# Attention's loop over pairs of heads, written out with constant waits on every engine

**Profiler page.** The page is one execution under the profiler, slowest core; times in us unless marked ns, Lnnn a source line. Parts: engine busy times, 40 slices in busy tenths (PEclk is TensorE's granted clock), DMA queues, the critical chain, the costliest instruction groups (busy, mean ns, idle before and its releaser), DMA issues.

```text
span 1016.5 us, 27755 instructions
## 1 busy us (share of the span) xinstructions
PE 983.2 (97%) x10129; PEld 856.9 (84%) x10130; DVE 773.8 (76%) x1197; ACT 419.4 (41%) x830; POOL 201.6 (20%) x192
## 2 busy tenths in 40 slices
PE   6888999999999999999999999999999999999997
PEld 2357888888888999999999999888888888888996
DVE  8998999999958378574664799786777787767674
ACT  7975666666636365353532433211221122112211
POOL 1035665555404112221210000010010001000101
PEclk9979999999999999999999999999999999999999
DMA  4883867677327656234221800030110001000100
GB/s 152 304 298 147 282 204 285 189 250 252 117 55 263 229 179 219 96 116 157 72 76 57 288 2 1 1 97 1 42 41 0 0 31 42 1 1 1 42 1 32
DMA packets 66560, 117.46 MB, mean 116 GB/s; under 512 B 27120, under 2 KB 36384, under 8 KB 64464
## 3 DMA queue, kind: packets, MB, share of 16 engines
q1 hardware_dynamic: 62480, 103.45, 30.0%
q0 software_dynamic: 4032, 13.37, 3.8%
HBM read 91.41 MB, written 25.40 MB: 115 GB/s over the span
## 4 chain that ended last, share of the span: by engine, by line
PE 88%; issue 1%; DVE 1%; ACT 1%; DMA 0%; POOL 0%; DVEq 0%; POOLq 0%; ACTq 0%
PE psum L1831 29%; PE psum L1839 14%; PE psum L1316 11%; PE psum L1325 11%; PE psum L593 9%; PE psum L465 9%; PE psum L607 2%; PE psum L1302 1%; PE psum L909 1%; DVE f_eg L1784 0%; ACT a_pr L701 0%; PE psum L1365 0%; DMA e_xin<-x_tokens,r_idx 0%; ACT a_ot L728 0%; PE psum L929 0%
## 5 line engine op out<-in xcount | busy, mean ns | idle before, releaser
L1784 DVE RECIPROCAL f_eg<-f_eg 128x512 f32<-128x512 f32 (+1 forms) x60 | 181.5, 3026 | 0.0
L1750 ACT ACTIVATE f_eg<-psum 128x512 f32<-128x512 f32 (+1 forms) x60 | 33.4, 556 | 317.0 <-PE psum L1831 317.0
L1831 PE MATMUL psum<-f_x,f_ghi 128*128 128x384 f32 (+2 forms) x480 | 138.1, 368 | 0.4 <-DVE f_x L1643 0.4
L1831 PE MATMUL psum<-f_x,f_vhi 128*128 128x384 f32 (+2 forms) x480 | 137.4, 367 | 0.0
L701 ACT ACTIVATE a_pr<-a_sc,a_nmax 128x576 f32<-128x576 f32 x144 | 110.9, 771 | 62.1 <-DVE a_nmax L640 61.8
L640 DVE CUSTOM_DVE_ANT_0 a_sc<-psum,a_bias 128x576 f32<-128x576 f32 x144 | 103.9, 743 | 13.9 <-issue 5.6
L1717 POOL DMA_INDIRECT out<-f_ob,f_cols x18 | 17.7, 985 | 458.2 <-ACT f_ob L1734 319.0
L465 PE MATMUL psum<-a_khi,a_qs 128*128 128x288 f32 x320 | 100.1, 333 | 5.1 <-DVE a_nmax L640 4.2
L593 PE MATMUL psum<-a_pt,a_v 32*64 32x128 f32 (+1 forms) x4608 | 100.3, 294 | 4.4 <-issue 3.0
L651 DVE STREAM_TRANSPOSE a_pt<-a_pr 128x576 f32<-128x576 f32 x144 | 104.1, 757 | 0.0
L1831 PEld LDWEIGHTS psum<-f_x,f_ghi 128*128 128x128 f32 x480 | 89.2, 188 | 13.6 <-DVE f_x L1643 0.6
(11 more groups left out here) (245 smaller groups left out, 2097.9 us busy)
## 6 DMA issues: line engine op xcount, KB each, us to landing
a_v<-v SPq DMA_DIRECT2D x16, 1152.0 KB, 5.6
e_raw<-ew SPq DMA_DIRECT2D x16, 1024.0 KB, 5.4
bias_ihj<-b_res SPq DMA_DIRECT2D x36, 288.0 KB, 2.8
a_bias<-bias_ihj SPq DMA_DIRECT2D x16, 576.0 KB, 6.5
a_qraw<-q SPq DMA_DIRECT2D x15, 576.0 KB, 4.4
a_kraw<-k SPq DMA_DIRECT2D x15, 576.0 KB, 5.4
xn_t<-e_yn SPq DMA_DIRECT2D x8, 576.0 KB, 3.1
x_tokens<-a_xp SPq DMA_DIRECT2D x64, 64.0 KB, 3.7
```

Source lines behind the costliest of these rows:

```text
L1750: e.activation(self.eg[:, k % 2, 0:w], self.g_ps[k % 2][:, 0:w], ACT.Exp, scale=-1.0).then_inc(self.s_e, 1)
L1784: e.reciprocal(x, x).then_inc(self.s_c, 1)
L1831: mm = e.matmul(acc[:, 0:width], a, b, start=(q == 0 and i == 0), stop=(q == KD - 1 and i == 2))
```

**Timings so far.**

| what | value |
|---|---|
| median of 3 runs | 1021.96 us (1019.72 to 1022.39) |
| profiled execution: span | 1016.5 us |
| TensorE matmul busy in the span | 983.2 us (97%) |
| VectorE busy in the span | 773.8 us (76%) |
| 225 to 250 us (attention): TensorE, VectorE, ScalarE, GpSimd busy | 24.88, 23.48, 16.83, 15.81 us |
| 450 to 475 us (experts): TensorE, VectorE, ScalarE, GpSimd busy | 25.00, 17.30, 11.62, 6.05 us |

**Computes.**

```python
scores = scale * np.matmul(q, k.transpose(0, 1, 3, 2))
scores = scores + bias.transpose(2, 0, 1)[None, :, :, :]   # from log distances, a small MLP
scores = scores - np.max(scores, axis=-1, keepdims=True)
attn = np.exp(scores)
attn = attn / (np.sum(attn, axis=-1, keepdims=True) + 1e-09)
x = np.matmul(attn, v)
...
# then a top-1 mixture of 8 experts, and a gated feed-forward layer with RMS norm
```

**Change tried.** All programs run the same 16 pairs in Python's loop instead of the hardware's. Every pair number is then a constant, so every wait has a constant, no branch is left, and `sem.apart`, which acts on register values alone, drops out. The conditions are mended to hold for constants; the matmuls, vector operations and transfers and their order on each engine are the same.

```diff
     def each_pair(e, pair):
 
-        pair(0, 0, 0)
-        with e.Fori(0, NPAIR // 2 - 1) as it:
-            pair(it * 2 + 1, 1, it)
-            pair(it * 2 + 2, 0, it + 1)
-        pair(NPAIR - 1, 1, NPAIR // 2 - 1)
+        for p in range(NPAIR):
+            pair(p, p % 2, p // 2)
...
     # split_k and split_q (GpSimd)
-        if not isinstance(it, int):
+        if not isinstance(it, int) or it:
             e.wait_ge(s_s, sem.at(s_s, (pair - 1) * TPP))
...
             def next_bias(slots):
-                if not isinstance(p, int) and u == 1:
-                    with e.If(uses % 2 == 1):
-                        for s in slots:
-                            e.wait_ge(s_b, sem.at(s_b, p * TPP + min(2 * s + 2, TPP)))
-                            sem.apart(e, p)
-                            load_bias(e, (p // B + 1) % (H // 2), s)
+                if p % B == B - 1 and p < NPAIR - 1:
+                    for s in slots:
+                        e.wait_ge(s_b, sem.at(s_b, p * TPP + min(2 * s + 2, TPP)))
+                        load_bias(e, p // B + 1, s)
...
     # add_logits (GpSimd)
-            if not isinstance(p, int):
-                e.wait_ge(s_ql, sem.at(s_ql, p + 3))
-                sem.apart(e, p)
+            e.wait_ge(s_ql, sem.at(s_ql, min(p + 3, NPAIR - 1)))
...
-        with e.Fori(1, NPAIR // 2) as it:
+        for it in range(1, NPAIR // 2):
             for u in range(2):
                 split_k(e, it, u)
                 split_q(e, it, u)
                 if u == 0:
-                    with e.If(it > 1):
+                    if it > 1:
                         add_logits(it * 2 - 3, 1)
```

**Effect.** New time over old: 1.0249, so slower.

The written-out kernel took 1046.01 us (median of 6 runs, 1042.19 to 1049.0), beside 1020.27 us for the kernel before (1017.94 to 1022.39). The ratio is 1.0249, with a 95% interval of 1.0233 to 1.0265: slower.

A forecast was written before the change was run, and what follows sets the result against it. TensorE and VectorE were taken as nearly balanced, VectorE becoming the limit with constants; of at most 14 x 0.68 = 9.5 us, 14 x 0.45 = 6.3 us would be regained, giving 1015.7 us, between 1008 and 1024.

The forecast's parts named there:

- the 6.3 us of gain: VectorE in attention's loop: two thirds of its idle time regained, 14 x 0.45 = 6.3 us.
- Code: Written-out loop in attention: 24 more 16 KB packets, TensorE waiting 0.5 us each, 12 us, about 1028 us; slower: chance 0.17.
- The loop's body was not fetched anew on each round.: In and around attention of the kernel before: only 8 packets, 0.13 MB, of instructions were fetched.
- TensorE's 20.3 us of issue before weight loads: TensorE's weight loads in a 150 us stretch of attention: 20.3 us of idle time was issue, 1.9 us a pair.
- 0.20 us between two calls of the scores: TensorE's chain: two score calls take 1.26 instead of 1.06 us, the excess read as register, wait and semaphore work.
- The piece of 0.53 us: TensorE's chain in the kernel before: one call of the scores, 4 matmuls, was taken to last 0.53 us.
- A pair takes about 13.6 us.: Attention's loop, pairs 1 to 14 of 16: each was taken to last about 13.6 us.
- attention's end moves everything behind it by as much: After attention: what follows on TensorE moves up by as much as the loop gains, 6.3 us.

**Why the prediction was wrong.**

The forecast was 1015.7 us, between 1008 and 1024; 1046.01 us was measured. The main cause of the slowdown: TensorE's straight program has to be fetched while it runs, a packet of 16 KB for each 256 instructions, and a packet that is asked for while q, k and v are being loaded comes too late. TensorE then stands at the edge, mostly in the middle of a run of matmuls, fourteen times in attention of the profiled execution, 29.7 us in all, where the kernel before stood once, 2.5 us. With TensorE back in the loop and all other engines still written out, the kernel took 1017.23 us; with TensorE alone written out, 1039.29 us; and with the bulk transfers cut to a few columns, the written-out kernel (985.57 us) was even faster than the looped one with the same cut (988.06 us), and only two of the fourteen stops were left, 3.0 us.

Two steps failed. The sum that gave 1015.7 us had no term for fetching TensorE's code, which was left to a rival at 12 us; the stops at the edges came to 29.7 us. And the wait that constants were to remove on TensorE was for the most part not one of registers and semaphores, so of the 6.3 us of gain only about 2.5 us came where fetching was out of the way.

- *"Code", named as the strongest way to the other side, with 24 more packets at half a microsecond each, 12 us.* The mechanism was right; the stop and its chance were mis-sized. There were 31 more packets (61 instead of 30). Most cost nothing, and fourteen edges stopped TensorE for 1.2 to 3.4 us, 2.1 us on average. The sum that was missing: a packet's start after TensorE passed the edge before it (0.1 to 1.6 us where the DMA engines were idle until then, 2.6 to 5.4 us at the twelve stops under the loads), about 1 us of transfer, and 1.2 to 1.6 us until TensorE goes on, against the time in which TensorE uses up 256 instructions. For the longest stop, at 138.4 us, that is 4.63 + 0.99 + 1.48 = 7.10 us against 3.69 us, so 3.41 us of standing. Rows of the kernel before would have warned, here weight loads in order of time:

```profile
151.37 0.80 PEld L593 LDWEIGHTS psum<-a_pt,a_v 32*64 32x64 f32 x48 [0.17 <-issue]
152.39 0.19 PEld L465 LDWEIGHTS psum<-a_khi,a_qs 128*128 128x128 f32 x1 [0.22 <-DVE a_nmax L640]
```

  From the first of 48 loads for the values to the next load of the scores 1.02 us pass. With their 48 matmuls these are 96 instructions, so in the values a packet is used up in less than 3 us.
- *The loop's body was not fetched anew on each round.* Right: from 100 to 250 us the kernel before fetched no code of this queue at all, though a round has about 1350 of TensorE's instructions. But the conclusion was not drawn from it: while the loop ran, TensorE did not depend on the DMA engines for its code.
- *TensorE's 20.3 us of issue before weight loads, and 0.20 us between two calls of the scores, are registers, waits and semaphore increments, and go with constants.* Wrong for all but a small part. They are there with constants too: the first two rows here, in the order of time of the weight loads of the kernel after, show 0.23 and 0.17 us before the first load of the scores and of the values.

```profile
118.57 0.19 PEld L462 LDWEIGHTS psum<-a_khi,a_qs 128*128 128x128 f32 x1 [0.23 <-issue]
...
119.95 0.86 PEld L586 LDWEIGHTS psum<-a_pt,a_v 32*64 32x64 f32 x49 [0.17 <-issue]
123.61 0.78 PEld L586 LDWEIGHTS psum<-a_pt,a_v 32*64 32x64 f32 x47 [2.79 <-issue]
```

  The kernel before has the same two gaps, 0.22 to 0.23 and 0.17 us, at the same places. They stand where TensorE changes between the products with the values (32*64 in the rows) and those of the scores (128*128). The third row is a stop at a packet's edge: no scores and no wait lie between its two halves.

  The 0.20 us are no cost of a second call either. In the chain of the kernel before, one call alone behind values takes 0.72 us, and a run of twelve matmuls takes 1.79 us instead of 1.59:

```profile
132.84 0.72 PE psum L465 x4
152.47 1.79 PE psum L465 x12
```

  So about 0.2 us come once with each run of scores, however long it is. The piece of 0.53 us stood behind the last small product, and there the chain counts the start of the call to that product: the like piece at 128.90 us begins 0.26 us after its first matmul. The chain of the kernel after has both pieces as they were:

```profile
131.71 0.52 PE psum L462 x4
133.25 1.26 PE psum L462 x8
```

  Only the gap before the last small product has a part that goes. In the loop it is 0.46 to 0.48 and 0.23 us in turn, with constants 0.23 us each time; first two of the kernel before, then one of the kernel after:

```profile
141.51 1.28 PEld L607 LDWEIGHTS psum<-a_xw,a_ot 128*128 128x128 f32 x10 [0.48 <-issue]
155.21 1.28 PEld L607 LDWEIGHTS psum<-a_xw,a_ot 128*128 128x128 f32 x10 [0.23 <-issue]
```

```profile
113.10 1.28 PEld L600 LDWEIGHTS psum<-a_xw,a_ot 128*128 128x128 f32 x10 [0.23 <-issue]
```

  That is about 0.13 us a pair, not 1.9 us.
- *Two thirds of VectorE's idle time, 6.3 us, come back.* Wrong in size. Where fetching was out of the way (bulk transfers cut), constants on all engines brought 988.06 - 985.57 = 2.5 us, and VectorE's idle time before its score instruction did not shrink; 100 to 250 us, the written-out kernel, then the looped one:

```profile
L642 DVE CUSTOM_DVE_ANT_0 a_sc<-psum,a_bias 128x576 f32<-128x576 f32 x100 | 72.0, 742 | 7.3 <-issue 5.5 <-PE psum L471 0.5
```

```profile
L649 DVE CUSTOM_DVE_ANT_0 a_sc<-psum,a_bias 128x576 f32<-128x576 f32 x98 | 70.5, 742 | 7.2 <-issue 3.7 <-ACT a_pr L710 3.1
```

  With full transfers and TensorE in its loop, constants on the four other engines brought about 1.7 us (ratio 0.9981, 0.9969 to 0.9993).
- *A pair takes about 13.6 us.* It took 13.9 us (150 us for 10.8 pairs); the sum does not rest on it.
- *That attention's end moves everything behind it by as much.* Right, the other way: attention was 25.3 us longer and the span 25.4 us.

The Trainium skill's page "Runtime: NRT & Kernel Launch", section "Instruction fetch mechanics", says that an engine's program is fetched in blocks of 256 instructions, ahead of time, and that crossing a block's edge is mostly hidden. The block agrees with the distances of the stops here; "mostly hidden" holds for most edges met with idle DMA engines and fails under the loads, by 26.6 us at twelve edges.

One thing stays open. With TensorE alone written out the ratio was 1.0187, with all engines 1.0249. The stops of the two profiled executions sum to 22.0 and 29.7 us, but their spans are 1039.7 and 1041.9 us, only 2.2 us apart; with TensorE alone written out, TensorE ran 13.7 us of attention at half its clock, against 6.8 us with all engines. So the sums of the stops alone do not explain the difference, and why the stops are longer beside constants on the other engines, that is, which loads then meet which packets, was not tried.

**What to carry to other kernels.**

Before a loop is written out on an engine with many short instructions, compare how fast the engine uses up 256 of them with how long a packet of code takes when the loads are at their fullest, not on average. A loop whose code is not fetched anew costs little even with waits from registers, here about 1.7 us in 1019 for four engines, and 2.5 us for all engines where the bulk transfers were cut. If anything is written out, let it be the sparse engines, with the dense one left in its loop: that was the fastest kernel here with all its transfers, by those 1.7 us. A run of matmuls that breaks off with "issue" where the program has no wait is a sign of fetching, and the queue of instructions shows it.

**What was not expected of the hardware.**

The granted clock fell after the two longest stops. Stretches of the kernel after (us; busy us of TensorE, weight loads, VectorE, ScalarE, GpSimd; granted clock, DMA share, GB/s): ahead of the stop, in it, behind it, and later.

```profile
130.00:138.00 8.00, 8.00 (x203) 6.78 (x203) 6.50 (x17) 4.93 (x15) 5.30 (x5) 1.00 0.44 140
138.40:141.80 3.40, 0.31 (x16) 0.01 (x1) 1.68 (x4) 1.32 (x4) 2.13 (x1) 1.00 0.98 270
142.50:145.90 3.40, 3.40 (x56) 2.90 (x55) 2.28 (x6) 1.58 (x4) 0.00 (x0) 0.50 0.21 82
146.00:150.00 4.00, 4.00 (x73) 3.58 (x70) 3.34 (x8) 2.10 (x7) 0.00 (x0) 1.00 0.02 4
```

For 3.4 us after the stop the clock was 0.50 of its full rate, 1.2 instead of 2.4 GHz, and the score matmuls followed one another every 0.23 to 0.24 us (three of them started at 142.25, 142.48 and 142.71 us) instead of about every 0.13 us. It rose again while TensorE worked on without a break. The same followed the stop of 3.05 us at 185.8 us. The two stretches cost at most 2 x 1.7 us, half their length, so these two stops were paid for once more behind them. With TensorE alone written out the clock was at 0.50 three times in attention, for 3.4, 6.8 and 3.4 us, behind stops of 2.5, 2.9 and 2.0 us. And though TensorE kept a round of about 1350 instructions in the loop, in the written-out kernel its packets began only after, or within about a microsecond of, its passing the edge before: it did not run far ahead.
